# Attention and two feed-forward blocks on one core: token blocks of 448 in place of 512 and 256 in the second half

### What does this kernel compute?

```python
def _moe2_ref(x, w1, w2, w3, w_out):      # x (4608, 512), w1 and w2 (512, 1024)
    a = x @ w1
    b = x @ w2
    h = a * b @ w3                        # w3 (1024, 1024)
    return (h @ w_out).astype(np.float32) # w_out (1024, 512)
```

### What does the change do?

`BLOCKS` holds the size of a block for each of the five pairs. Before: four pairs of 512 and one of 256 (a pair holds two blocks). After: one pair of 512 and four of 448. Since 448 is no multiple of 128, a row block of 128 tokens can lie across the border of the two blocks of a pair; so the products of both blocks now lie one behind the other in `prod`, a row block is a slice of the whole, and one that begins in the first block waits for the products of both. The places in y and out come from the sums of the sizes. Row blocks per half: 8 for 512, 7 for 448, 4 for 256.

```diff
-    BLOCKS = [NT] * (TILES // 2) + [NT // 2]
+    BLOCKS = [NT] + [448] * 4
+
+    BEGIN = [2 * sum(BLOCKS[:pair]) for pair in range(len(BLOCKS) + 1)]
...
-        prod = fr[:, 32512:40704].rearrange("p (f t r n) -> p f t r n", f=4, t=2, r=2)
+        prod = fr[:, 32512:40704].rearrange("p (f r n) -> p f r n", f=4, r=2)
...
-            c = size // P
-            return [*range(c, 2 * c), *range(c)]
+            blocks = range(2 * size // P)
+            return [c for c in blocks if c * P >= size] + [c for c in blocks if c * P < size]
...
-                    at = 2 * NT * pair + size * t
+                    at = BEGIN[pair] + size * t
...
-                t, at = divmod(c * P, size)
...
-                    pe.wait_ge(prod_low, 2 * (groups + f) + (1 if t == 1 else 2))
-                    gh, gl = (prod[:, f, t, r, at:at + P] for r in range(2))
+                    pe.wait_ge(prod_low, 2 * (groups + f) + (1 if c * P >= size else 2))
+                    gh, gl = (prod[:, f, r, c * P:(c + 1) * P] for r in range(2))
...
-                copy(prod[:, n % 4, t, 0, 0:size], sums[:, (n % 2, 2 + n % 2)[t], 0:size]).then_inc(prod_high, 1)
+                copy(prod[:, n % 4, 0, t * size:(t + 1) * size], sums[:, (n % 2, 2 + n % 2)[t], 0:size]).then_inc(prod_high, 1)
...
-                high, low = (prod[:, n % 4, t, r, 0:size] for r in range(2))
+                high, low = (prod[:, n % 4, r, t * size:(t + 1) * size] for r in range(2))
```

More of the change, by code:

```diff
@@ L72, in build @@
     SCORE_SCALE = float(D) ** -0.5 / POOL
+    assert BEGIN[-1] == T and all(size * 2 % P == 0 for size in BLOCKS)
     assert (H, D, S % ROWS, T % NT, KT, FF // F2, DM) == (8, 64, 0, 0, 4, 2, NT)
@@ L530, in store_rows @@
                     sp.wait_ge(rows_added, rows_of_kind(half, i))
-                    sp.dma_start(out[2 * NT * (half // 2) + c * P:2 * NT * (half // 2) + (c + 1) * P, :], buf[:, c % 4, :]
+                    at = BEGIN[half // 2] + c * P
+                    sp.dma_start(out[at:at + P, :], buf[:, c % 4, :]
                                  ).then_inc(rows_stored, DMA)
```

### Where does the old version spend its time?

The page is one execution under the profiler, slowest core; times in us unless marked ns, Lnnn a source line. Parts: engine busy times, 40 slices in busy tenths (PEclk is TensorE's granted clock), DMA queues, the critical chain, the costliest instruction groups (busy, mean ns, idle before and its releaser), DMA issues.

```text
span 1571.3 us, 20652 instructions
## 1 busy us (share of the span) xinstructions
PE 1514.6 (96%) x7564; PEld 1227.2 (78%) x7564; DVE 925.8 (59%) x1351; ACT 445.8 (28%) x780; POOL 271.6 (17%) x282
## 2 busy tenths in 40 slices
PE   6989999999999999999999999999999999999987
PEld 5757767778787777777788888878888888888877
DVE  5768888887887878887853233433533542542423
ACT  3322232222322322323223232322322232322221
POOL 2868877420000000000000002002002002001000
PEclk9989999999999999999999999999999999999999
DMA  7755665532222221313111020564374364464463
GB/s 220 233 164 147 203 205 182 178 118 53 82 61 77 66 60 57 87 30 114 31 42 54 1 81 24 177 239 156 139 288 153 147 263 178 149 238 155 169 242 151
DMA packets 102060, 212.65 MB, mean 135 GB/s; under 512 B 44656, under 2 KB 45680, under 8 KB 102000
## 3 DMA queue, kind: packets, MB, share of 16 engines
q1 hardware_dynamic: 93552, 178.28, 33.8%
q0 software_dynamic: 8448, 33.56, 6.3%
HBM read 162.53 MB, written 49.28 MB: 135 GB/s over the span
## 4 chain that ended last, share of the span: by engine, by line
PE 84%; DVE 8%; issue 4%; ACT 2%; DMA 1%; SPq 0%; DVEq 0%; ACTq 0%
PE ps L574 44%; PE ps L722 22%; PE ps L744 12%; DVE att L1073 2%; PE ps L599 2%; PE ps L627 2%; ACT fr L822 1%; DVE g L1092 1%; DVE fr L1100 1%; PE ps L586 1%; DVE att L1036 1%; DVE fr L1087 1%; PE ps L640 1%; DVE att L1045 1%; ACT att L832 0%
## 5 line engine op out<-in xcount | busy, mean ns | idle before, releaser
L574 PE MATMUL ps<-fr 128*128 128x512 f32 x3648 | 869.4, 396 | 16.2 <-DVE fr L1087 8.3
L574 PEld LDWEIGHTS ps<-fr 128*128 128x128 f32 x3648 | 681.2, 189 | 175.9 <-issue 16.6
L722 PE MATMUL ps<-fr 128*128 128x512 f32 (+1 forms) x1680 | 355.1, 372 | 14.9 <-issue 14.8
L722 PEld LDWEIGHTS ps<-fr 128*128 128x128 f32 x1680 | 297.0, 192 | 70.5 <-issue 18.1
L744 PE MATMUL ps<-fr 128*128 128x512 f32 x864 | 199.2, 389 | 0.0
L370 POOL TENSOR_TENSOR att<-fr 128x1024 f32<-128x1024 f32 (+1 forms) x5 | 10.9, 2173 | 1046.8 <-DMA fr<-y_scratch 1046.8
L744 PEld LDWEIGHTS ps<-fr 128*128 128x128 f32 x864 | 162.0, 188 | 33.4
L1092 DVE TENSOR_TENSOR g<-g,ps 128x512 f32<-128x512 f32 x144 | 98.5, 684 | 122.6 <-ACT g L822 121.4
L822 ACT ACTIVATE att<-ps 128x512 f32<-128x512 f32 (+4 forms) x226 | 100.5, 460 | 241.6 <-PE ps L722 152.9
L1087 DVE TENSOR_TENSOR fr<-g,fr 128x512 fp32r<-128x512 f32 x144 | 107.7, 748 | 101.0 <-ACT fr L822 101.0
L822 ACT ACTIVATE fr<-g 128x512 fp32r<-128x512 f32 x144 | 91.0, 632 | 248.5 <-DVE g L1092 248.5
(11 more groups left out here) (68 smaller groups left out, 875.5 us busy)
## 6 DMA issues: line engine op xcount, KB each, us to landing
fr<-w_w_sums_scratch SPq DMA_DIRECT2D x80, 896.0 KB, 6.4
fr<-w_w_out_split_scratch SPq DMA_DIRECT2D x40, 512.0 KB, 8.3
w_w_sums_scratch<-fr POOLq DMA_DIRECT2D x16, 896.0 KB, 4.5
att<-in_k SPq DMA_DIRECT2D x32, 288.0 KB
att<-in_v SPq DMA_DIRECT2D x32, 288.0 KB
att<-in_q SPq DMA_DIRECT2D x64, 144.0 KB
x_scratch<-att SPq DMA_DIRECT2D x32, 288.0 KB, 2.1
io<-x_scratch SPq DMA_DIRECT2D x9, 1024.0 KB, 5.3
```

What stands on the lines that cost most here:

```text
L574: last = pe.matmul(dst, s_, m_, start=start and j == 0 and e == 0, stop=stop and j == len(terms) - 1 and e == 2)
L722: done = pe.matmul(dst, st, mv, start=i < 3 and j == 0 and e == 0, stop=j == 1 and e == 2, skip_group_check=True)
```

### How fast was the old version?

| | |
|---|---|
| time, median of 3 | 1567.63 us (1567.48 to 1567.86) |
| profiled execution | 1572.96 us, span 1571.3 us |
| TensorE matmul (PE) busy | 1514.6 us, 96% |
| VectorE, ScalarE, GpSimd busy | 59%, 28%, 17% |
| mean granted TensorE clock | 0.987 |
| chain that ended last: PE, issue | 84%, 4% |
| of it L574 (first feed-forward), L722 (`block`), L744 (`rows`) | 44%, 22%, 12% |
| loads of the ring, 896 KB each: issue to landing | median 6.4 us |
| loads of wf, 512 KB each: issue to landing | median 8.3 us |

### What happened to the run time?

The kernel now needs 0.81% less time.

The time after is 1557.95 us (median of ten runs, 1552.66 to 1562.68), before it was 1568.72 us beside it (ten runs, 1562.23 to 1581.8): a ratio of the runs of 0.9919, 95% interval 0.9892 to 0.9945, so 0.8% faster, some 13 us (the two medians lie 10.8 us apart). The forecast was 1561 us, 1555 to 1567.

What follows compares the result with a forecast made beforehand. TensorE's matmuls and gaps were taken to set the second half's end. With matmul cost unchanged within 1 us, 1567.6 - 12.5 (old waits) + 5.5 (new waits) gave about 1561 us, range 1555 to 1567.

Steps and rivals of the forecast that it cites:

- The waits of the short pair go: Second half, pair of 256: its four TensorE waits for weight loads, 1.16 + 5.93 + 1.18 + 4.25 = 12.5 us, vanish.
- The new pairs wait 5 to 6 us: Second half, four pairs of 448: each of eight halves waits 0 to 1.3 us for the load behind the split weights.
- The matmuls cost the same within 1 us: Second half, TensorE: 336 x (4 x 230 + 124) ns becomes 336 x (230 + 4 x 203), the same within 1 us.
- The sum: Whole kernel: 1567.6 - 12.5 + 5.5 = about 1561 us, head and tail unchanged.
- The strongest way to slower: Pairs of 448: matmuls 7 ns above the line (9.4 us), all eight halves waiting 1.3 us (10.4): 1575 us; slower 0.07.

### Why was the prediction right, and by which terms?

The main cause: before, the short last pair of blocks, 256 columns wide, ran faster than its weights could be loaded. TensorE waited four times in it, 12.5 us in all, for loads that the wider blocks hide. With the old sizes put back into the changed kernel those waits were back (12.3 us), and so was the time (1572.32 us, 1.0023 of the kernel before, 1.0002 to 1.0044). By the two profiles 14.8 us of the second half are gone: 12.8 us of waits (14.8 to 2.0, with the small ones elsewhere), 3.9 us of slow clock, and some 2 us are given back.

- **The waits of the short pair go (forecast 12.5 us).** Right. A load of weights into the ring of five buffers needs 4.7 us when nothing stands before it; 30 matmuls of 256 columns give it 3.7. Behind the four loads of wf, the matrix of the row products (512 KB each), it lands 14.3 to 15.9 us after the half's first issue, and the groups give it some 10 (72 matmuls and the wait before). With the same sizes but the wf loads issued one group later, the two long waits fell from 5.93 and 4.25 us to 1.99 and 1.04.
- **The new pairs wait 5 to 6 us (0 to 1.3 in each of eight halves).** This is the term that was mis-sized: the eight halves of 448 wait once, 0.29 us. The forecast carried over the 15.9 us of the pair of 256 as the time from a half's first issue to the landing of the load behind wf. In the one half of 448 that waited that load landed after 14.8 us, and in the other seven before it was needed, at about 14.6. Nor is it one fixed time: in the half of 512 before that waited 0.47 us it was 16.75 us. The load is itself issued 42 matmuls after the first, so its issue moves with the width. The margin is small: with one pair of 384, which gives some 12.5 us, both halves waited (2.08 and 1.72 us). That the wide pairs hardly wait is seen in two profiles: in the kernel with that one pair of 384 its four halves of 448 had no wait. For the timed runs that were not profiled it is not shown.
- **The matmuls cost the same within 1 us.** Slightly off: the 203 ns forecast for 448 columns came, but the 230 ns for 512 were read from the longest row of its kind (37.22 us). 162 matmuls of 448 columns took 32.99 us, 203.6 ns each, and the line between 512 (37.04 us, 228.6 ns) and 256 (9.59 us for 78, 122.9 ns) gives 202.2 ns. Over 1344 matmuls that is about 1.9 us, an estimate, against the change; it closes the sum 12.8 + 3.9 - 1.9 = 14.8.
- **A term that was missing: the clock behind a wait.** The rows before showed it already, as 42 matmuls of 256 columns took 5.27 us behind a wait of 1.16 us, but 6.68 and 7.78 us behind 5.93 and 4.25 us. The granted clock was 0.50 in the first microseconds of those two pieces. It cost 3.9 us, and the forecast counted the waits alone. The Trainium skill, "TensorE: Matmul & The Clock Gate", "Part 1: The HAM clock gate", says that the engine is throttled by default to half its clock and that activity releases it; this case's traces agree, at 0.50 right behind the two long waits and 1.00 from 1127 to 1488 us, where no wait is longer than 0.4 us.
- **The sum.** Forecast were 12.5 - 5.5, about 7 us less (1561 us). The two profiles show 14.8 us less in the second half: nothing of the 5.5 but 0.3, another 3.9 of clock, less 1.9 of dearer matmuls. The timed runs give 0.9919 of 1568.72 us, 12.7 us less, with an interval of 8.6 to 16.9, which holds the 14.8 and not the 7. The measured 1557.95 us lies in the range of 1555 to 1567 all the same, 3 us below the forecast, and that is in part luck: 14.8 us off the forecast's own start of 1567.6 would be 1552.8 us, below the range, and 0.9919 of it 1554.9 us, at its edge. The mechanism was right, the size of the new pairs' waits and the missing clock were not.
- **The strongest way to slower** (matmuls of 448 at 7 ns above the line, and eight waits of 1.3 us) did not come: 1.4 ns and 0.29 us.

What is left open: why the load behind wf landed after 15.9 us in the first half of the pair of 256 and after 14.2 to 14.8 us in the pairs of 384 and 448 that waited. In the last half of a kernel one load stands behind wf and not two (14.3 us with 256 columns, 14.2 with 384), which may be a part of it. No run took that apart.

### What carries over to other kernels?

When blocks of work share a load of fixed size, the shortest block sets whether the load is hidden: compare the time from issue to landing with the matmuls between issue and use for that block, not for the mean. Uneven remainders (four of 512 and one of 256) are better spread out, if the middle size still covers the load; with blocks of 448 it did to within 0.3 us (one of eight halves waited), with 384 it didn't. Count a wait of several microseconds on TensorE at more than its length (here 1.4 and 2.5 us more), and look at the granted clock behind it.

### What did the runs show of the hardware that was not expected?

The clock was halved behind waits far shorter than the two long ones of the kernel before. First two windows: the kernel with a pair of 384, the start of the piece behind the wait of 2.08 us, and the piece behind 1.72 us. Third window: the kernel before with the loads of wf one group later, behind the wait of 1.99 us. Columns: stretch, its length, PE's busy time (matmuls), granted clock, DMA share, GB/s.

```profile
1482.90:1485.00 2.10, 2.08 (x7) 0.50 0.47 189
...
1532.00:1539.00 7.00, 7.00 (x41) 1.00 0.01 2
...
1503.00:1505.00 2.00, 2.00 (x10) 0.50 0.94 379
```

Behind 2.08 and 1.99 us TensorE ran at 0.50, behind 1.72 us at 1.00; the two waits of the kernel with 384 columns came after 21 us of matmuls without a wait, the one of 1.99 us after 5.3 us. What makes the difference is not shown.

The DMA engines were full while the loads of a half ran: 413 GB/s at a share of 1.02 in the pair of 256 (1499.00 to 1504.20 us before). In a half of 448 that doesn't wait they are full as well, from the issue of wf up to where the next ring load is needed:

```profile
1134.00:1147.80 13.80, 13.80 (x70) 12.79 (x69) 6.43 (x11) 3.84 (x8) 0.00 (x0) 1.00 0.99 403
```

That row has the busy time of PE, weight loads, VectorE, ScalarE and GpSimd, then clock, share and GB/s. So 448 columns don't ease the load; they give it just the time that it needs. The Trainium skill, "DMA: Bandwidth & Descriptors", section "Specifications", gives 435 GB/s as the ceiling of the fabric at SBUF; 403 to 413 here, over 5 and 14 us, agree with it (single windows of 1 us show up to 438).
